# Two feed-forward stages after attention: seven products for every chunk pair of stage 1, and row norms by four columns through DRAM

### What does this kernel compute?

```python
s = kn.transpose(0, 2, 1) @ qn / tau        # kn, qn: k and q over their norms, 256 x 256 scores
a = softmax(s)
x = v @ a                                   # 6016 x 256
h = np.maximum(x @ w_in, 0.0)               # stage 1, 2048 hidden
x = h * h @ w_out
rms = np.sqrt(np.mean(x * x, axis=-1, keepdims=True) + 1e-06)
xn = x / rms * rms_g                        # stage 2, 1536 hidden
g = xn @ w_gate
out = (g * (1.0 / (1.0 + np.exp(-g))) * (xn @ w_val)) @ w_out2
```

### What does the change do?

- In stage 1's full tiles all 8 pairs take the seven products; the eight-product form is gone, and the sums of the left operands are made for all pairs.
- The split right operands and their sums have two sets, used in turn, in both stages.
- In pairs 1 and 3 of a tile the second chunk's square is made by VectorE in place of ScalarE.
- The row of square sums is copied from one partition, written to DRAM and read back as 4 columns on up to 128 partitions; root, reciprocal and the four refining steps work on those; the result goes to DRAM and is broadcast to all partitions. Four DMAs a tile are added.
- GpSimd combines the products with one instruction less a stage-2 tile, two less a stage-1 tile; side work has other places in the order, among them the square sum of the last stage 1 tile, which moves from step 7 to step 5 of stage 2's first tile, and its root and reciprocal from steps 9 to 11 to steps 8 and 9.
- Buffers are laid out anew.

```diff
-SEVENS1 = PAIRS1 // 2
...
-        right_hi = sbuf("right_hi", [P, SPLIT, HALF_TILE], F32R)
-        right_lo = sbuf("right_lo", [P, SPLIT, HALF_TILE], F32R)
-        right_sum = sbuf("right_sum", [P, 4, HALF_TILE])
+        right_hi = sbuf("right_hi", [P, 2, SPLIT, HALF_TILE], F32R)
+        right_lo = sbuf("right_lo", [P, 2, SPLIT, HALF_TILE], F32R)
...
+        right_sum = sbuf("right_sum", [P, 2, 4, HALF_TILE])
...
+            def spread_norms(t):
+                w = width1(t)
+                n = w // NORM_COLS
+                columns_of_row = norm_row[0:w].rearrange("(p j) -> p j", j=NORM_COLS)
+                sp.wait_ge(row_copied, t + 1)
+                sp.dma_start(sum_row[0:w].unsqueeze(0), rinv[0:1, 0:w]).then_inc(sums_written, 16)
+                sp.wait_ge(sums_written, 16 * (t + 1))
+                sp.dma_start(sum_col[0:n, :], sum_row[0:w].rearrange("(p j) -> p j", j=NORM_COLS)).then_inc(sums_spread, 16)
+                sp.wait_ge(refined, 4 * (t + 1))
+                sp.dma_start(columns_of_row, rinv_col[0:n, :]).then_inc(row_written, 16)
+                sp.wait_ge(row_written, 16 * (t + 1))
+                sp.dma_start(rinv[:, 0:w], norm_row[0:w].partition_broadcast(P)).then_inc(row_loaded, 16)
+
             def store_x(t):
+                spread_norms(t)
...
             def normalise(t):
 
                 w = width1(t)
-                r, m, u = rinv[:, 0:w], minus_half_mean[:, 0:w], rms[:, 0:w]
-                pool.wait_ge(rinv_done, 2 * (t + 1))
+                n = w // NORM_COLS
+                r, m, u = rinv_col[0:n, :], minus_half_mean[0:n, :], rms[0:n, :]
+                pool.wait_ge(rinv_done, t + 1)
                 pool.tensor_tensor(u, r, r, ALU.mult).then_inc(refined, 1)
                 pool.wait_ge(refined, 4 * t + 1)
                 pool.tensor_tensor(u, u, m, ALU.mult).then_inc(refined, 1)
                 pool.wait_ge(refined, 4 * t + 2)
-                pool.tensor_tensor(u, u, three_halves[:, 0:1].to_broadcast([P, w]), ALU.add).then_inc(refined, 1)
+                pool.tensor_tensor(u, u, three_halves[0:n, 0:1].to_broadcast([n, NORM_COLS]), ALU.add).then_inc(refined, 1)
                 pool.wait_ge(refined, 4 * t + 3)
                 pool.tensor_tensor(r, r, u, ALU.mult).then_inc(refined, 1)
-                pool.wait_ge(refined, 4 * t + 4)
+                pool.wait_ge(row_loaded, 16 * (t + 1))
                 for c in range(DC):
-                    pool.tensor_tensor(y[:, c, 0:w], y[:, c, 0:w], r, ALU.mult).then_inc(x_normalised, 1)
+                    pool.tensor_tensor(y[:, c, 0:w], y[:, c, 0:w], rinv[:, 0:w], ALU.mult).then_inc(x_normalised, 1)
...
+            def row_copy(t, total):
 
                 w = width1(t)
                 act.wait_ge(ss_total, t + 1)
-                act.activation(minus_half_mean[:, 0:w], total[:, 0:w], ACT.Identity, scale=-0.5 / D,
-                               bias=minus_half_eps[:, 0:1]).then_inc(rms_ready, 1)
-                act.activation(rms[:, 0:w], total[:, 0:w], ACT.Sqrt, scale=1.0 / D, bias=eps_col[:, 0:1]).then_inc(rms_ready, 1)
+                act.activation(rinv[0:1, 0:w], total[0:1, 0:w], ACT.Copy).then_inc(row_copied, 1)
+
+            def root(t):
+
+                n = width1(t) // NORM_COLS
+                act.wait_ge(sums_spread, 16 * (t + 1))
+                act.activation(minus_half_mean[0:n, :], sum_col[0:n, :], ACT.Identity, scale=-0.5 / D,
+                               bias=minus_half_eps[0:n, 0:1]).then_inc(rms_ready, 1)
+                act.activation(rms[0:n, :], sum_col[0:n, :], ACT.Sqrt, scale=1.0 / D, bias=eps_col[0:n, 0:1]).then_inc(rms_ready, 1)
...
+            def seven_pair(t, p, buf):
+
+                s, n, slot, first = F1 * t + 2 * p, pair1(t, p), p % 2, known(t, 2) and p == 0
+                act.wait_ge(pre_ready, s + 1)
+                if first:
+                    act.wait_ge(hidden_done, F1)
+                    act.wait_ge(hidden_hi_done, F1)
+                else:
+                    act.wait_ge(first_squared, n)
+                    act.wait_ge(quarter_squared, n)
+                    act.wait_ge(raw_hi1_done, 2 * n - 1)
+                act.activation(act_out[:, 0, :], bank[2 * p % BANKS][:, :], ACT.Relu).then_inc(act_done, 1)
                 if not first:
+                    act.wait_ge(right_summed1, 4 * n - 2)
                 act.wait_ge(act_done, s + 1)
+                act.activation(right_raw[:, B12, :], act_out[:, 0, HALF_TILE:TILE], ACT.Square).then_inc(quarter_squared, 1)
+                if p == 3:
+                    y_square(t - 1)
                 if p == 4:
                     ss_high(t - 1)
+                act.wait_ge(pre_ready, s + 2)
+                if not first:
+                    act.wait_ge(second_squared, n)
+                    act.wait_ge(raw_hi1_done, 2 * n)
+                act.activation(act_out[:, 1, :], bank[(2 * p + 1) % BANKS][:, :], ACT.Relu).then_inc(act_done, 1)
+                act.wait_ge(act_done, s + 2)
+                if p not in DVE_SQUARES:
+                    act.activation(bank[(2 * p + 1) % BANKS][:, :], act_out[:, 1, :], ACT.Square).then_inc(second_squared, 1)
+                raw_high1(s, n, slot)
+                if p == 1 and known(t, 2):
+                    y_out1()
+                elif p == 1:
+                    m_out1(t - 1)
+                if p == 5:
+                    row_copy(t - 1, bank[1])
+                if p == 6:
+                    root(t - 1)
+                sums_high1(s, n, slot)
+                if p == 1:
+                    x_high(TILE, t + 1, 1 - buf)
 
...
-            def reciprocal_half(t, half):
-
-                h = width1(t) // 2
-                at = slice(half * h, (half + 1) * h)
+            def reciprocal(t):
+
+                n = width1(t) // NORM_COLS
                 dve.wait_ge(rms_ready, 2 * (t + 1))
-                dve.reciprocal(rinv[:, at], rms[:, at]).then_inc(rinv_done, 1)
+                dve.reciprocal(rinv_col[0:n, :], rms[0:n, :]).then_inc(rinv_done, 1)
...
             def seven_sums1(t, p):
 
-                s, n = F1 * t + 2 * p, seven1(t, p)
-                b11, b21, b22 = bank[2 * p % BANKS][:, 0:HALF_TILE], *[bank[(2 * p + 1) % BANKS][:, half * HALF_TILE:(half + 1) * HALF_TILE] for half in range(2)]
-                total = [right_sum[:, m, :] for m in range(4)]
+                s, n, slot = F1 * t + 2 * p, pair1(t, p), p % 2
+                first, second = bank[2 * p % BANKS], bank[(2 * p + 1) % BANKS]
+                b11, b12, b21, b22 = first[:, 0:HALF_TILE], right_raw[:, B12, :], second[:, 0:HALF_TILE], second[:, HALF_TILE:TILE]
+                total = [right_sum[:, slot, m, :] for m in range(4)]
                 dve.wait_ge(act_done, s + 1)
                 dve.scalar_tensor_tensor(out=b11, in0=b11, scalar=0.0, in1=act_out[:, 0, 0:HALF_TILE],
                                          op0=ALU.max, op1=ALU.mult).then_inc(first_squared, 1)
                 dve.wait_ge(hidden_lo_done, s - 2)
-                dve.wait_ge(pair_squared, 2 * n + 1)
+                dve.wait_ge(quarter_squared, n + 1)
                 dve.wait_ge(first_squared, n + 1)
-                dve.tensor_tensor(total[T1], b12_raw[:, :], b11, ALU.subtract).then_inc(right_summed1, 1)
-                dve.wait_ge(pair_squared, 2 * n + 2)
-                dve.tensor_tensor(total[T3], b22, b12_raw[:, :], ALU.subtract).then_inc(right_summed1, 1)
+                dve.tensor_tensor(total[T1], b12, b11, ALU.subtract).then_inc(right_summed1, 1)
+                if p in DVE_SQUARES:
+                    dve.wait_ge(act_done, s + 2)
+                    dve.scalar_tensor_tensor(out=second[:, :], in0=second[:, :], scalar=0.0, in1=act_out[:, 1, :],
+                                             op0=ALU.max, op1=ALU.mult).then_inc(second_squared, 1)
+                dve.wait_ge(second_squared, n + 1)
+                dve.tensor_tensor(total[T3], b22, b12, ALU.subtract).then_inc(right_summed1, 1)
                 dve.wait_ge(right_summed1, 4 * n + 1)
                 dve.tensor_tensor(total[T2], b22, total[T1], ALU.subtract).then_inc(right_summed1, 1)
-                dve.wait_ge(raw_hi1_done, 2 * n + 1)
-                dve.tensor_tensor(right_lo[:, 0, :], b11, f32(right_hi[:, 0, :]), ALU.subtract).then_inc(raw_lo1_done, 1)
                 dve.wait_ge(right_summed1, 4 * n + 3)
                 dve.tensor_tensor(total[T4], b21, total[T2], ALU.subtract).then_inc(right_summed1, 1)
+                dve.wait_ge(raw_hi1_done, 2 * n + 1)
+                dve.tensor_tensor(right_lo[:, slot, 0, :], b11, f32(right_hi[:, slot, 0, :]), ALU.subtract).then_inc(raw_lo1_done, 1)
...
             def tile1(t):
                 for p in range(PAIRS1):
-                    s = F1 * t + 2 * p
-                    if p % 2 == 0:
-                        seven_sums1(t, p)
-                    else:
-                        square1(t, 2 * p)
-                        sums_low(s - 2)
```

(125 more changed lines are left out.)

271 lines of the change are left out of this document (105 added, 166 removed).

### What does the profiler show before the change?

The page is one execution under the profiler, slowest core; times in us unless marked ns, Lnnn a source line. Parts: engine busy times, 40 slices in busy tenths (PEclk is TensorE's granted clock), DMA queues, the critical chain, the costliest instruction groups (busy, mean ns, idle before and its releaser), DMA issues.

```text
span 1142.9 us, 17594 instructions
## 1 busy us (share of the span) xinstructions
PE 1131.7 (99%) x6102; PEld 992.6 (87%) x6102; DVE 797.3 (70%) x1186; ACT 654.1 (57%) x994; POOL 382.4 (33%) x319
## 2 busy tenths in 40 slices
PE   9999999999999999999999899999999999999999
PEld 8898888888888888888887788888888888888898
DVE  6886777777767767767757666767667676776753
ACT  6767777777777777777644444434444443444443
POOL 0110565665545445545653011102111011110120
PEclk9999999999999999999999999999999999999999
DMA  9610101101101101001020101000010000100000
GB/s 369 243 47 1 60 2 65 42 24 66 37 1 38 34 4 37 28 10 38 21 99 1 56 19 38 19 19 18 18 37 18 18 18 18 37 18 14 20 4 30
DMA packets 21273, 48.19 MB, mean 42 GB/s; under 512 B 1888, under 2 KB 3936, under 8 KB 20832
## 3 DMA queue, kind: packets, MB, share of 16 engines
q1 hardware_dynamic: 20640, 46.93, 11.6%
q10 hardware_dynamic: 576, 0.52, 0.1%
HBM read 35.13 MB, written 12.32 MB: 42 GB/s over the span
## 4 chain that ended last, share of the span: by engine, by line
PE 94%; DVE 2%; DMA 2%; POOL 1%; ACT 1%; issue 1%; ACTq 0%; SPq 0%; DVEq 0%
PE bank L1127 18%; PE bank L1128 18%; PE bank L1129 18%; PE y_psum L1274 8%; PE y_psum L1272 8%; PE y_psum L1273 8%; PE y_psum L1300 3%; PE y_psum L1302 3%; PE y_psum L1301 3%; PE bank L1134 2%; DMA qk_raw<-k 1%; PE y_psum L1127 1%; PE y_psum L1129 1%; PE y_psum L1128 1%; DVE sq_sum L826 1%
## 5 line engine op out<-in xcount | busy, mean ns | idle before, releaser
L1103 DVE TENSOR_TENSOR right_raw<-bank,act_out 128x512 f32<-128x512 f32 x120 | 82.7, 690 | 115.8 <-PE bank L1129 110.7
L585 ACT ACTIVATE act_out<-bank 128x512 f32<-128x512 f32 (+1 forms) x192 | 112.5, 586 | 77.9 <-PE bank L1129 72.6
L1012 DVE TENSOR_TENSOR right_lo<-right_sum,right_hi 128x1024 fp32r<-128x1024 f32 x104 | 135.2, 1300 | 30.1 <-ACT right_hi L622 30.1
L402 POOL TENSOR_TENSOR x_lo<-x_raw,x_hi 128x512 fp32r<-128x512 f32 (+1 forms) x48 | 72.2, 1526 | 250.1 <-ACT x_hi L559 248.9
L1127 PE MATMUL bank<-x_hi,w_hi 128*128 128x512 f32 (+1 forms) x384 | 148.3, 386 | 0.1
L1128 PE MATMUL bank<-x_lo,w_hi 128*128 128x512 f32 (+1 forms) x384 | 148.2, 386 | 0.0
L1129 PE MATMUL bank<-x_hi,w_lo 128*128 128x512 f32 (+1 forms) x384 | 147.7, 385 | 0.0
L797 ACT ACTIVATE act_out<-bank 128x512 f32<-128x512 f32 x120 | 71.2, 595 | 110.3 <-PE bank L1129 110.3
L1272 PE MATMUL y_psum<-right_hi,left_hi 128*128 128x256 f32 x416 | 118.2, 284 | 0.0
L1273 PE MATMUL y_psum<-right_lo,left_hi 128*128 128x256 f32 x416 | 118.1, 284 | 0.0
L1274 PE MATMUL y_psum<-right_hi,left_lo 128*128 128x256 f32 x416 | 118.0, 284 | 0.0
(11 more groups left out here) (169 smaller groups left out, 2853.8 us busy)
## 6 DMA issues: line engine op xcount, KB each, us to landing
x_raw<-vT SPq DMA_DIRECT2D x11, 512.0 KB, 4.2
normalised_x<-y SPq DMA_DIRECT2D x11, 512.0 KB, 3.0
x_raw<-normalised_x SPq DMA_DIRECT2D x11, 512.0 KB, 3.7
outT<-y SPq DMA_DIRECT2D x11, 512.0 KB, 2.7
qk_raw<-q SPq DMA_DIRECT2D x9, 512.0 KB, 8.9
qk_raw<-k SPq DMA_DIRECT2D x9, 512.0 KB, 10.4
win_raw<-w_in SPq DMA_DIRECT2D x4, 512.0 KB, 11.5
qk_raw<-w_out SPq DMA_DIRECT2D x2, 1024.0 KB, 12.0
```

The lines of the kernel that those rows point to most:

```text
L402: pool.tensor_tensor(x_lo[:, buf, c, 0:w], x_raw[:, c, 0:w], f32(x_hi[:, buf, c, 0:w]), ALU.subtract).then_inc(x_lo_done, 1)
L585: act.activation(act_out[:, f % 2, 0:w], bank[f % BANKS][:, 0:w], ACT.Relu).then_inc(act_done, 1)
L1012: dve.tensor_tensor(right_lo[:, RAW:, :], right_sum[:, :, :], f32(right_hi[:, RAW:, :]), ALU.subtract).then_inc(hidden_lo_done, 2)
L1103: dve.tensor_tensor(raw, halves(bank[2 * k + 1][:, :]), halves(act_out[:, k, :]), ALU.mult).then_inc(hidden_done, 1)
```

### How fast was the old version?

| what | value |
|---|---|
| time, median of 3 runs | 1145.4 us |
| the profiled execution: its own time, and its span | 1144.74 us, 1142.9 us |
| granted TensorE clock, mean | 0.999 |
| TensorE, VectorE, ScalarE, GpSimd busy | 1131.7, 797.3, 654.1, 382.4 us |
| a relu of 512 columns on ScalarE; a square of 256, of 512 | 595 ns; 402 to 418, 602 to 615 ns |
| the high part of four sums on ScalarE (1024 columns) | 1062 ns |
| other 1024-column steps of ScalarE, once a tile each | 1028 to 1050 ns |
| a difference of 256 columns on VectorE; of 512; of 1024 | 412 to 424; 679; 1370 ns |
| relu times value on VectorE, 256 columns, 512 columns | 432, 690 ns |
| half a tile's reciprocal on VectorE (256 columns), two a tile | 1742 ns |
| the four refining steps on GpSimd (128 x 512) | 1040, 2155, 1040, 1287 ns |
| shortest DMA issues to landing: 192 KB, 0.5 KB, 1 KB | 1.9, 4.2, 4.6 us |

### Did it help?

The kernel now needs 0.83% more time.

The changed kernel takes 1155.6 us (median of 4 runs, 1155.24 to 1156.21) against 1145.9 us before (median of 4 runs): a ratio of 1.0083, 95% interval 1.0065 to 1.0100. It is slower by 0.8%. The time forecast was 1133 us.

What follows compares the result with a forecast made beforehand. The prediction took TensorE as the bound where the change acts, as long as VectorE and ScalarE keep up. Sum: 1145.4 - 9.2 (products) - 4.5 (entry of stage 2) + 1.3 (waits) = 1133 us, range 1129.5 to 1141.

Steps and rivals of the forecast that it cites:

- The gain of the products: Stage 1's full tiles: a chunk pair's products take 2.51 us, not 2.72; 0.21 us x 44 pairs = 9.2 us saved.
- The gain at the entry of stage 2: TensorE's single 5.1 us idle behind ScalarE's copy of y: shorter norm work, two steps earlier, wins back 4 to 5 us.
- ScalarE and VectorE both fit, at about 90% and 83%: Per 5.2 us pair, ScalarE needs about 4.1 us plus 0.7 us of side work, VectorE about 4.3 us.
- the 1 to 2 us of waits in all: Pairs with side work (squares of y, copies of the sums) exceed a period; 1.3 us entered in the sum.
- The strongest counter-case: ScalarE late at squares of y and spread sums; TensorE loses 1.5 us in 11 tiles, 16 us: 1148 us; slower: 0.07.
- The transfers' price: Four short transfers added to the norms, 2 to 4 us each, estimated from the earlier profile's smallest.
- the range that was forecast: For ScalarE's side work behind the high parts plus v tiles loaded one turn earlier: 1134 to 1138 us.

### Why was the prediction wrong?

The prediction had two gains and one loss: 9.2 us from seven products in place of eight, 4 to 5 us at the entry of stage 2, and 1 to 2 us of waits on ScalarE and VectorE. The gains are there. The loss is what failed: 1.3 us were taken for it, and in ten tiles of stage 1 TensorE stood idle 16.0 us. These ten tiles are counted from one square sum to the next, a small matmul which TensorE issues once a tile; the first five are called early here and the last five late. The main cause is ScalarE's new order: undone alone, it gave back 13.6 us of the 1155.6. A load stuck in SyncE's queue is nearly as large: moved alone, it gave back 11.2.

- **The gain of the products was right.** Seven products take 2.51 us and the eight took 2.72, four times a tile: 0.84 us off a tile of 43.03 us leaves 42.19. With ScalarE's order, the loads and the square sum's place all mended, the late tiles measured 42.31 us.
- **The gain at the entry of stage 2 is there, but for one of its two reasons only.** TensorE's wait of 5.1 us for the copy behind the store of the normalised x is gone. The prediction had the new chain of norms shorter, and starting two steps earlier. It is not shorter: from the square sum to the store it took 23.4 us before and takes 25.6 us now. Only the earlier start helped; the store comes 6.4 us sooner behind the last tile of stage 1. From the last square sum inside stage 1 to the end the kernel is 7.1 us shorter. By the same 0.21 us a pair, 0.6 us of that are three pairs of products that lie behind this square sum; what gave the last 1.4 us was not taken apart.
- **"ScalarE and VectorE both fit, at about 90% and 83%" was near enough as a busy share and failed as an argument.** They were busy 83% and 82% of a stretch in stage 1. But the shares say nothing of the order. The failed step is the 1 to 2 us of waits in all that were taken from them: the ten tiles took 430.2 us before, forty pairs were to save 8.4 of them, and so they should have taken 421.8 us and took 446.8. Of these 25.0 us, 18.8 fall in the five early tiles and 6.1 in the late ones. The strongest counter-case had the right place, ScalarE at the squares of y, with 16 us; it was given a small chance, though the order of the instructions in the diff shows it.
- **Main cause, the order on ScalarE.** The change put the squares of y (2.1 us) between the relus of pair 3's two chunks, and the high part of the square sums between those of pair 4's. VectorE then stood idle 1.21 us for the second relu and ScalarE 1.10 us for VectorE's sums, and the pair after it was late at the one spot where TensorE has no slack: the square sum, which borrows a bank that pair 4 still holds. With both put behind the pair's high parts and nothing else changed, the late tiles went from 43.2 to 42.4 us and the kernel from 1155.6 to 1141.9 us.
- **Second cause, the queue.** The prediction looked at the chain of norms only at the entry of stage 2 and put what it does in stage 1 at nothing. In the first five tiles the way from the square sum to the store was 17.4 to 19.7 us long and became 21.2 to 23.4 us, as each of the four transfers waits for the one before it and for an engine in between, and ScalarE's root waits for its turn behind the pair's other work; in later tiles it stayed within 0.5 us of what it was. The next tile of v is issued behind that chain on the same queue, so ScalarE waited up to 4.4 us for it in the early tiles. With those loads alone issued one turn earlier the kernel took 1144.4 us.
- **The transfers' price.** The estimate was 2 to 4 us each. Measured from issue to landing, they took 1.6 and 1.9 us for two of the three of 2 KB and 3.6 us for the broadcast of 256 KB; the first one took 1.2 us at most, as the next, which waits for it, was issued 1.15 us behind it. So each was cheap, and the cost lay in what stood behind them. The Trainium skill, "DMA: Bandwidth & Descriptors", section "Anatomy of one DMA — SWDGE (gpsimd) path", has a fixed cost of about 2.0 us, to which the time of the bytes is added, for another path than this one; the small transfers here stay below it and the broadcast lies above. The same section says that a semaphore wait is done by the issuing sequencer ahead of the dispatch. The trace agrees: in the tile with the 4.4 us wait the load needs nothing from the chain, but was issued at 236.04 us, 1.7 us behind the store that ends the chain.
- **The two together** gave 1137.2 us, inside the range that was forecast. They do not add up (11 and 14 us alone, 18 together), as both delay ScalarE ahead of the same wait. In the early tiles the loads alone gave back 10 us and the order alone 8.3; in the late tiles the order gave back 3.3 and the loads nothing. What is left between the 428.5 us that the ten tiles then took and 421.8 is 1.9 us in the first tile, 1.3 in the next two, 2.3 in one tile where the loop is taken again, and about 0.2 in each of the six others.
- **A side effect was not foreseen:** of the 25.0 us, TensorE's idle time is 16.0. The rest, about 9.0 us, is work that took longer: 430.8 us busy where 421.8 were due. Part of that is the lower clock behind some stops (0.98 on average in the early tiles). With both causes removed TensorE was busy 424.8 us, so 6.1 of the 9.0 us came with the stops; the other 3.0 stay open.
- **A wait moved and was not removed** when only the square sum was put behind the products of pair 3: the kernel took 1150.0 us. TensorE then stopped 0.2 to 1.9 us at the up product of chunk 13, for the copy of the sums out of the same bank.

### What carries over to other kernels?

Where two engines hand a result back and forth, their busy shares (83% and 82% here) do not show whether they keep up: look for side work placed between two hand-overs of one chain, and put it where the partner has something to do. Then find the operation of the bottleneck that takes a buffer early, as the square sum does here; a delay of the engines that feed it shows there first. When a chain of small transfers is added to a queue, ask what stands behind it; a load that needs nothing from the chain should be issued ahead of it.

### What did the runs show of the hardware?

- TensorE's granted clock fell after some of its stops, and not after others of about the same length. In the changed kernel it stayed at 1.00 behind the first stop in stage 1, of 2.4 us. It was 0.50, the lower level of 1.2 GHz, from 259 to 261 us, behind waits of 0.8, 1.2 and 2.6 us that ended at 246.3, 253.1 and 258.7 us. In the rows the granted clock is the third number from the end:

```profile
core 0: us, PE busy (x) PEld busy (x) DVE busy (x) ACT busy (x) POOL busy (x), PEclk, DMA share, GB/s
120.00:130.00 10.00, 9.91 (x64) 9.09 (x65) 8.96 (x16) 8.46 (x17) 7.13 (x5) 1.00 0.01 0
259.00:261.00 2.00, 2.00 (x9) 1.91 (x10) 1.96 (x2) 1.88 (x4) 2.00 (x2) 0.50 0.00 0
```

The matmuls of 256 columns start 0.21 us apart in the second of these stretches and 0.12 us apart at the full clock.

- ScalarE stopped where its loop is taken again. At the start of the loop's second pass its next relu came 3.3 us late with nothing in the profile that it waited for (the row is from the kernel with ScalarE's order and the early loads together; three other variants show 3.1 to 3.5 us there):

```profile
394.35 0.60 ACT L703 ACTIVATE act_out<-bank 128x512 f32<-128x512 f32 x1 [3.32 <-issue]
```

That tile took 44.5 us and not 42.4. The Trainium skill, "Runtime: NRT & Kernel Launch", section "Instruction fetch mechanics", says that a taken branch out of the fetched window stalls for the target's code; the place and the missing releaser agree with it, but no run here tested it. In the kernel of before ScalarE was idle 2.8 us ahead of that relu in every tile, and no more at this one, and TensorE didn't wait.

- A reciprocal of 128 x 4 took 168 ns on VectorE and one of 128 x 256 took 1742 ns. Spread over the partitions, the norms' reciprocals cost VectorE almost nothing (0.17 us a tile and not 3.5), but it was not VectorE's time that was short.
